# A fused attention and two-layer MLP kernel: the reciprocals of the softmax sums travel through DRAM and come back as wide rows

### What does this kernel compute?

```python
scores = scale * q @ k.T + minimum(bias, 0)      # causal, 576 x 576 per head
attn = exp(scores - max(scores))
attn = attn / (sum(attn) + 1e-9)
x = attn @ v                                     # heads side by side: 2304 x 512
h = ((x @ w1) * (x @ w2)) @ w3 @ w_out           # first MLP
...                                              # second MLP: SoLU, layer norm, w_out
```

### What was edited?

The 16 x 4 spreading transposes, ScalarE's widening and ScalarE's copy of the bank are gone. In their place TensorE transposes the reciprocals of a pair once (128 x 128, of which 8 rows are used), VectorE copies 8 x 128 of it to SBUF (`rT`), SyncE stores these 4 KB to DRAM (`store_r`), and when the store has landed, loads them back with two broadcasting transfers of 64 partitions each (`load_r`). The stores and loads stand in SyncE's program behind each pair's other loads, so `load_kb(p)` comes after `load_r(p - 2)`. The main values alternate between banks 6 and 7, and VectorE's division of pair p's main values moves from u = 1 to u = 4 of pair p + 1.

```diff
...
             nmax = sb(ph, "nmax", [P, NSTAT])
             rsum = sb(ph, "rsum", [P, 2, NSTAT])
             rsume = sb(ph, "rsume", [P, NSTAT])
-            rinv = sb(ph, "rinv", [P, NSTAT, 1])
-            rwide = sb(ph, "rwide", [P, 2 * QT, D])
+            rinv = sb(ph, "rinv", [P, P])
+            rT = sb(ph, "rT", [2 * QT, P])
             rmain = sb(ph, "rmain", [P, QT * P])
             with ExitStack() as pr:
                 rel_lo = sb(pr, "rel_lo", [32, NB, S], f32r)
...
                 store_w3o(n + 1)
             store_w3o(3)
 
+            def store_r(p):
+
+                e.wait_ge(rT_ready, p + 1)
+                e.dma_start(r_dram[p % 2].rearrange("t c n -> (t c) n"), rT[:, :]).then_inc(r_stored, 16)
+
+            def load_r(p):
+
+                e.wait_ge(r_stored, 16 * (p + 1))
+                since(e, xmain_ready, p)
+                for c in range(2):
+                    dst = rmain[64 * c:64 * c + 64, :].rearrange("p (t n) -> p t n", n=P)
+                    e.dma_start(dst, r_dram[p % 2][:, c, :].partition_broadcast(64)).then_inc(rmain_loaded, 16)
+
             def load_pair(p, par, more=True):
 
                 load_kb(p, par)
...
                     load_k(p + 2, par)
                 e.wait_ge(pv_all, p - 1)
                 load_v(p, par)
-
+                store_r(p - 1)
+                load_r(p - 1)
+
+            store_r(0)
+            load_r(0)
             for p in range(2, PAIRS - 2):
                 load_pair(p, p % 2)
                 if p % 2 == 0 and RAWS + p // 2 - 1 < NWA:
...
             load_kb(PAIRS - 1, 1)
             e.wait_ge(pv_all, PAIRS - 2)
             load_v(PAIRS - 1, 1)
+            store_r(PAIRS - 2)
+            load_r(PAIRS - 2)
+            store_r(PAIRS - 1)
+            load_r(PAIRS - 1)
             for n in range(NWA, NWA + NWO):
                 load_raw(n)
             e.wait_ge(x_ready, PAIRS)
...
                 x = POFF[NU - 1] + 4 * P
                 e.transpose(ps[:, TB + NU % 2, 0:P], prob[:, x:x + P], ident[:, :])
 
-                e.transpose(ps[:, TB + NU % 2, P:2 * P], rinv[:, NSTAT - 1, :].broadcast_to([P, P]), ident[:, :])\
+                e.transpose(ps[:, TB + NU % 2, RC:RC + P], rinv[:, :], ident[:, :])
+                e.transpose(ps[:, TB + NU % 2, P:2 * P], rinv[:, NSTAT - 1:NSTAT].broadcast_to([P, P]), ident[:, :])\
                     .then_inc(trans_done[NU], 1)
 
             def values(p, i, par, units):
...
                 for u in units:
                     e.wait_ge(pT_ready[u], p + 1)
                 if units[0] == 0:
-                    since(e, xmain_ready, p)
+                    since(e, xmain_ready, p - 1)
                     e.wait_ge(v_loaded[par], 32 * (i + 1))
                 v = vv[par]
                 blocks = ([], [])
...
                             block += P
                 for both in zip(*blocks):
                     for c, (t, j, block) in enumerate(both):
-                        mm = e.matmul(ps[64 * c:64 * c + 64, OB, P * t:P * t + P], v[:, c, j, :],
+                        mm = e.matmul(ps[64 * c:64 * c + 64, OB + par, P * t:P * t + P], v[:, c, j, :],
                                       pT[:, block:block + P], start=(j == 0), stop=(j == t))
                 if units[-1] == NU - 2:
                     mm.then_inc(pv_main, 1)
...
                 u = NU - 1
                 e.wait_ge(pT_ready[u], p + 1)
                 e.wait_ge(pT_ready[NU], p + 1)
+                e.wait_ge(rT_ready, p + 1)
                 for j in range(5):
                     for c in range(2):
                         x = PTOFF[u] + P * j + TAIL * c
                         mm = e.matmul(ps[64 * c:64 * c + 64, TOB, TOC:TOC + TAIL], vv[par][:, c, j, :],
                                       pT[:, x:x + TAIL], start=(j == 0), stop=(j == 4))
                 mm.then_inc(pv_all, 1)
-
-            def spread_rinv(p):
-
-                e.wait_ge(rwide_ready, p + 1)
-                for t in range(QT):
-                    mm = e.transpose(ps[:, RB, P * t:P * t + P],
-                                     rwide[:, 2 * t:2 * t + 2, :].rearrange("p c d -> p (c d)"), ident[:, :])
-                mm.then_inc(rinv_spread, 1)
 
             def mlp1_hidden(n, f):
 
...
                             values_tail(p - 1, 1 - par)
                         if u == NU - 1 and not more:
                             transpose_last(p)
-                            spread_rinv(p)
                         next_scores(u)
                     if u == NU - 1 and more:
                         transpose_last(p)
-                        spread_rinv(p)
                     if u == EARLY_AT:
                         values(p, i, par, EARLY_UNITS)
 
...
                 since(e, rinv_ready, p)
                 e.activation(rsume[:, :], rsum[:, par, :], ACT.Copy, bias=EPS_SUM).then_inc(rsume_ready, 1)
 
-            def widen_rinv(p):
-                e.wait_ge(rinv_ready, p + 1)
-                since(e, rinv_spread, p)
-                e.activation(rwide[:, :, :], rinv[:, 0:2 * QT, :].broadcast_to([P, 2 * QT, D]), ACT.Copy)\
-                    .then_inc(rwide_ready, 1)
-
-            def copy_rinv(p):
-                e.wait_ge(rinv_spread, p + 1)
-                since(e, xmain_ready, p)
-                e.activation(rmain[:, :], ps[:, RB, :], ACT.Copy).then_inc(rmain_ready, 1)
-
             def copy_pT(p, u):
 
                 e.wait_ge(trans_done[u], p + 1)
...
 
             def pair(p, i, par, before, more):
                 for u in range(NU):
-                    if u == 5:
-                        widen_rinv(p)
                     if u in ACT_COPIES:
                         copy_pT(p, u)
                     if u == NU - 2:
                         copy_pT(p, NU - 1)
-                    if u == NU - 1 and not more:
-                        copy_rinv(p)
                     if u < 3:
                         exps(p, par, 4 + u)
                         if u == 2:
...
                         exps(p + 1, 1 - par, u - 3)
                     else:
                         mlp1_hidden(0, u - 3)
-                    if u == NU - 1 and more:
-                        copy_rinv(p)
                     if u == 0 and not more:
 
 
...
                 e.wait_ge(trans_done[u], p + 1)
                 if u == NU:
                     e.tensor_copy(pT[:, PTOFF[NU]:PTW], ps[:, TB + NU % 2, 0:2 * P]).then_inc(pT_ready[u], 1)
+                    since(e, r_stored, 16 * p)
+                    e.tensor_copy(rT[:, :], ps[0:2 * QT, TB + NU % 2, RC:RC + P]).then_inc(rT_ready, 1)
                     return
                 w = P * BLOCKS[u]
                 e.tensor_copy(pT[:, PTOFF[u]:PTOFF[u] + w], ps[:, TB + u % 2, 0:w])\
                     .then_inc(pT_ready[u], 1)
 
-            def divide_main(p):
-
-                e.wait_ge(rmain_ready, p + 1)
+            def divide_main(p, par):
+
+                e.wait_ge(rmain_loaded, 32 * (p + 1))
                 e.wait_ge(pv_main, p + 1)
-                e.tensor_tensor(xT[:, bass.ds(p * S, QT * P)], ps[:, OB, :], rmain[:, :], ALU.mult)\
+                e.tensor_tensor(xT[:, bass.ds(p * S, QT * P)], ps[:, OB + par, :], rmain[:, :], ALU.mult)\
                     .then_inc(xmain_ready, 1)
 
             def divide_tail(p):
...
                 for u in range(NU):
                     if u == 4:
                         e.wait_ge(rsume_ready, p + 1)
-                        e.reciprocal(rinv[:, :, 0], rsume[:, :]).then_inc(rinv_ready, 1)
+                        e.reciprocal(rinv[:, 0:NSTAT], rsume[:, :]).then_inc(rinv_ready, 1)
                     if u not in ACT_COPIES and u < NU - 1:
                         copy_pT(p, u)
                     if u == 0 and before:
...
                         mlp1_hidden(0, u - 3)
                     if u == NU - 1 and more:
                         copy_pT(p, NU)
-                    if u == 1 and before:
-                        divide_main(p - 1)
+                    if u == DIVIDE_AT and before:
+                        divide_main(p - 1, 1 - par)
                     if u == 1 and not more:
                         x_split(0)
 
...
                     pair(2 * i + par, i, par, True, True)
             pair(PAIRS - 2, PAIRS // 2 - 1, 0, True, True)
             pair(PAIRS - 1, PAIRS // 2 - 1, 1, True, False)
-            divide_main(PAIRS - 1)
+            divide_main(PAIRS - 1, 1)
             divide_tail(PAIRS - 1)
             mlp1_hidden(0, 4)
 
...
```

More of the change, by code:

```diff
@@ L72, with attention_mlp @@
 OB = 6
-RB = 7
-def attention_mlp(nc, qT, kT, v_main, v_tail, s_in, w3T, w_out1, w12, w_in, w_out2, g, w3o_dram, rel_dram, out):
+RC = 3 * P
+DIVIDE_AT = 4
+def attention_mlp(nc, qT, kT, v_main, v_tail, s_in, w3T, w_out1, w12, w_in, w_out2, g, w3o_dram, rel_dram, r_dram, out):
     f32, f32r, bf16 = mybir.dt.float32, mybir.dt.float32r, mybir.dt.bfloat16
@@ L197, in attention_mlp @@
         pT_ready = sems("pT_ready", NU + 1)
```

(6 more changed lines are left out.)

### Where does the old version spend its time?

The page is one execution under the profiler, slowest core; times in us unless marked ns, Lnnn a source line. Parts: engine busy times, 40 slices in busy tenths (PEclk is TensorE's granted clock), DMA queues, the critical chain, the costliest instruction groups (busy, mean ns, idle before and its releaser), DMA issues.

```text
span 764.7 us, 12846 instructions
## 1 busy us (share of the span) xinstructions
PE 749.3 (98%) x4902; PEld 675.3 (88%) x4902; DVE 391.0 (51%) x622; ACT 284.4 (37%) x639; POOL 182.8 (24%) x177
## 2 busy tenths in 40 slices
PE   9998999999999999999999999999899999999998
PEld 8877888888888999999999999999788888888886
DVE  4875778778774321222212212124885665656653
ACT  3545676676774221222312212224123222322231
POOL 4516766665630270000000000003620000000000
PEclk9998999999999999999999999999999999999999
DMA  8695688676630060000000000000000000000001
GB/s 249 200 251 189 171 218 200 172 185 170 173 106 1 1 220 1 1 1 0 0 0 0 0 0 0 0 1 28 27 1 28 27 14 27 14 27 27 14 27 41
DMA packets 26056, 53.80 MB, mean 70 GB/s; under 512 B 5168, under 2 KB 13360, under 8 KB 26032
## 3 DMA queue, kind: packets, MB, share of 16 engines
q1 hardware_dynamic: 26032, 53.47, 24.9%
HBM read 41.19 MB, written 7.55 MB: 64 GB/s over the span
## 4 chain that ended last, share of the span: by engine, by line
PE 83%; DVE 9%; DMA 3%; SPq 2%; issue 1%; ACT 1%; POOL 1%; DVEq 0%; ACTq 0%; POOLq 0%
PE ps L678 26%; PE ps L795 13%; PE ps L770 12%; PE ps L741 12%; PE ps L603 6%; PE ps L635 4%; DVE kst L1049 2%; PE ps L779 2%; PE ps L572 2%; PE ps L573 2%; DMA w_raw<-w_out 2%; DVE wb_lo L1165 1%; DMA raw<-w 1%; PE ps L583 1%; PE ps L584 1%
## 5 line engine op out<-in xcount | busy, mean ns | idle before, releaser
L678 PE MATMUL ps<-x_hi,wa_hi 128*128 128x384 f32 x384 | 129.4, 337 | 0.8 <-DVE x_lo L1112 0.8
L678 PE MATMUL ps<-x_hi,wa_lo 128*128 128x384 f32 x384 | 129.0, 336 | 0.0
L678 PE MATMUL ps<-x_lo,wa_hi 128*128 128x384 f32 x384 | 128.9, 336 | 0.0
L1117 DVE TENSOR_TENSOR ab<-a_sb,ps 128x384 f32<-128x384 f32 x48 | 26.6, 554 | 194.2 <-ACT a_sb L893 194.2
L860 ACT ACTIVATE prob<-ps,nmax 128x128 f32<-128x128 f32 (+2 forms) x144 | 78.4, 551 | 49.3 <-DVE nmax L1083 49.3
L678 PEld LDWEIGHTS ps<-x_hi,wa_hi 128*128 128x128 f32 x384 | 72.6, 189 | 1.1 <-issue 1.0
L1083 DVE TENSOR_REDUCE nmax<-ps 128x1 f32<-128x384 f32 (+4 forms) x112 | 68.0, 620 | 10.8 <-PE ps L586 4.6
L678 PEld LDWEIGHTS ps<-x_lo,wa_hi 128*128 128x128 f32 x384 | 72.6, 189 | 0.0
L678 PEld LDWEIGHTS ps<-x_hi,wa_lo 128*128 128x128 f32 x384 | 72.5, 189 | 0.0
L893 ACT ACTIVATE a_sb<-ps 128x384 f32<-128x384 f32 x48 | 23.6, 492 | 127.2 <-PE ps L678 127.2
L603 PE MATMUL ps<-ident,prob 128*128 128x128 f32 x384 | 62.7, 286 | 6.4 <-DVE xT L1106 5.1
(11 more groups left out here) (133 smaller groups left out, 1533.7 us busy)
## 6 DMA issues: line engine op xcount, KB each, us to landing
qraw<-qT SPq DMA_DIRECT2D x32, 288.0 KB, 4.3
kraw<-kT SPq DMA_DIRECT2D x32, 288.0 KB, 4.8
kb<-kst SPq DMA_DIRECT2D x16, 288.0 KB
out<-osb SPq DMA_DIRECT2D x18, 256.0 KB, 2.0
vv<-v_main SPq DMA_DIRECT2D x16, 256.0 KB, 4.2
raw<-w SPq DMA_DIRECT2D x8, 512.0 KB, 6.7
w_raw<-w3T SPq DMA_DIRECT2D x7, 512.0 KB, 4.2
w_raw<-w_out SPq DMA_DIRECT2D x8, 256.0 KB, 4.8
```

Of the source, the lines that this page charges most:

```text
L678: mm = e.matmul(o, x[:, f, ws], y[:, k, :], start=(k == 0 and t == 0), stop=(k == KT - 1 and t == 2))
L1117: e.tensor_tensor(ab[:, f % 2, :], a_sb[:, f % 2, :], ps[:, 2 * (f % 2) + 1, 0:NT], ALU.mult)\
```

### How long did it take before?

| | before |
|---|---|
| time, median of 3 runs | 762.29 us (762.2 to 764.15) |
| the profiled execution's own time | 766.46 us |
| its span in the profile | 764.7 us |
| TensorE (PE) busy | 749.3 us, 98% of the span |
| VectorE (DVE) busy | 391.0 us, 51% |
| ScalarE (ACT) busy | 284.4 us, 37% |
| GpSimd (POOL) busy | 182.8 us, 24% |
| granted TensorE clock, mean of the span | 0.993 of full speed |

### Faster or slower?

The kernel now needs 8.0% more time.

The changed kernel takes 823.88 us (median of 4 runs, 820.39 to 825.5) where the kernel before takes 762.29 us: 1.080 times as long, with a 95% interval of 1.075 to 1.084. The profiled execution took 825.5 us with a span of 823.8 us, 59.1 us more than before.

What follows compares the result with a forecast made beforehand. The prediction took TensorE to bound the stage of the pairs: 762.3 - 5.6 for the transposes + 28 for waits for kb + 11 for weight loads ahead of kb, about 796 us, range 777 to 814.

Steps and rivals of the forecast that it cites:

- The direction: Whole kernel: chances of 0.91 for slower, 0.03 for within 0.3%, 0.06 for faster.
- the wait for kb: TensorE stands about 2 us for kb in each of 14 pairs, 28 us, plus 11 us for weight loads.
- the store landed: SyncE's store of the reciprocals was to take about 2.0 us, like that of out.
- the issues behind it: Behind the store, three issues of 0.5 us: the two broadcasts and kb's own first part.
- kb's second part landed: The landing of kb was to take about 3.5 to 4.3 us, like that of q.
- the weight load added: In six pairs a 512 KB weight load just ahead of kb adds 1.8 us each, 11 us.
- The clock: The prediction has no term for TensorE's clock; its only losses are 28 us and 11 us of waits.
- The saving of the transposes: On TensorE, three of four spreading transposes fewer save 0.35 us a pair, 5.6 us over 16 pairs.
- The small gap: On TensorE, one pair follows the other every 11.64 us with hardly a gap, so TensorE bounds the pairs.
- The way in which it could have been faster: Store and kb each land in some 1.5 us, kb comes in time, only the transposes' saving is left: 757 us.

### Why was the prediction right and wrong?

The main cause: all loads go through SyncE's queue in program order, and the change put kb of pair p (the lower halves of k and the bias rows) behind the store and the loads of pair p - 2's reciprocals. These exist only when pair p - 1 begins, and kb is wanted 6 us later. TensorE waited 41.5 us for kb in 14 pairs, and its granted clock fell to half behind ten of those waits, which cost another 18 us or more. With that hold alone on the kernel before, with constants that nobody reads, the kernel took 817.8 us. With the store and the loads of the reciprocals moved ahead of the k loads, so that no kb stands behind a store that has yet to be allowed, the waits for kb fell to 2.0 us and the time to 781.3 us. With the round trip taken out of the changed kernel, and ones in place of the reciprocals, it took 763.1 us, as the kernel before.

The prediction was 796 us, at most 814; 823.9 was measured.

**The direction, and the wait for kb: right, the size in part by luck.** The prediction took 2 us in each of 14 pairs and 1.8 us more in six of them that have a 512 KB weight load ahead of kb, 39 us in all. The trace after has 41.5 us: 1.6 us on average in eight pairs, 4.8 us in the other six. The parts were off in both directions, and that they nearly cancel is luck: the store landed in 1.2 us and not 2.0, the issues behind it took 1.95 us and not 1.5 (196.14 to 198.09 us in the pair whose wait ended at 202.22 us), kb's second part landed 4.1 us after its issue, where the prediction had 3.5 to 4.3 us (its rows show only the 4.3), and the weight load added 3.2 us and not 1.8.

**The clock: a term that was missing, and the step that failed.** The prediction treated a wait as time lost once, and took the work behind it at its old speed. After a wait of 2.37 us, which ended at 202.22 us, the windows of the changed kernel read (busy time of each engine with its instructions, then the granted clock):

```profile
202.00:204.00 2.00, 1.78 (x8) 1.78 (x9) 0.39 (x1) 0.00 (x0) 0.00 (x0) 0.56 1.03 240
204.00:206.00 2.00, 2.00 (x14) 1.68 (x14) 0.69 (x3) 1.29 (x5) 1.26 (x2) 0.50 1.01 214
206.00:208.00 2.00, 2.00 (x22) 1.88 (x18) 0.85 (x2) 1.02 (x4) 1.92 (x2) 0.50 0.42 85
208.00:210.00 2.00, 2.00 (x16) 1.64 (x13) 0.71 (x2) 0.00 (x0) 1.92 (x4) 0.74 0.00 0
```

Over 6 us of work ran at half the clock behind a stop of 2.4 us. With matmuls of zeros in the waits and nothing else altered, the clock stayed at 1.00 (from 90 to 290 us) and the kernel took 806.0 us, 17.9 us less. That is more likely too little than too much for the clock, since the zeros and the waits left beside them took about 47 us, 6 us longer than the waits they replaced. An estimate from the changed kernel's windows of 1 us: about 49 us of work between 86 and 274 us ran at 0.50, and half of it, some 25 us, is the loss.

**The saving of the transposes: not there.** The prediction said that TensorE bounds the pairs and one follows the other with hardly a gap, so that three transposes fewer save 0.35 us a pair, 5.6 us in all. Without the round trip the rest of the change took 763.1 us, the time of before within 0.3%. The small gap was the sign that was passed over. The kernel before, lines of GpSimd (POOL), VectorE and TensorE in the timeline:

```profile
172.45 1.28 POOL L467 TENSOR_TENSOR wa_lo<-raw,wa_hi 128x512 fp32r<-128x512 f32 x1
...
172.94 2.00 DVE L1049 SCALAR_TENSOR_TENSOR kst<-kraw,kst 64x1152 fp32r<-64x1152 f32 x1
...
174.98 0.42 DVE L1092 COPY pT<-ps 128x256 f32<-128x256 f32 x1
...
175.43 0.46 DVE L1106 TENSOR_TENSOR xT<-ps,pT 64x64 f32 x2
...
175.94 0.75 PEld L603 LDWEIGHTS ps<-ident,prob 128*128 128x128 f32 x7 [0.27 <-DVE xT L1106]
...
177.85 0.20 PE L586 MATMUL ps<-maskt,identb 128*128 128x64 bf16 x1
...
178.15 1.15 POOL L426 TENSOR_SCALAR kst<-kraw 128x1152 fp32r<-128x1152 f32 x1 [4.42 <-PE ps L586]
...
184.10 1.27 POOL L467 TENSOR_TENSOR wa_lo<-raw,wa_hi 128x512 fp32r<-128x512 f32 x1
```

And the changed kernel without its round trip, first GpSimd and VectorE, then TensorE:

```profile
180.22 1.27 POOL L483 TENSOR_TENSOR wa_lo<-raw,wa_hi 128x512 fp32r<-128x512 f32 x1
...
180.59 0.27 DVE L1081 COPY rT<-ps 8x128 f32<-8x128 f32 x1
180.89 1.81 DVE L1040 SCALAR_TENSOR_TENSOR kst<-kraw,kst 64x1152 fp32r<-64x1152 f32 x1
182.73 0.42 DVE L1084 COPY pT<-ps 128x256 f32<-128x256 f32 x1
183.19 0.46 DVE L1097 TENSOR_TENSOR xT<-ps,pT 64x64 f32 x2
```

```profile
172.06 0.98 PE L619 MATMUL ps<-ident,prob 128*128 128x128 f32 x7 [0.25 <-DVE xT L1097]
...
183.70 0.98 PE L619 MATMUL ps<-ident,prob 128*128 128x128 f32 x7 [0.33 <-DVE xT L1097]
```

A pair takes 11.64 us before and after (183.70 - 172.06). In both kernels TensorE's seven transposes wait until VectorE has divided the tail, a pair's last 64 rows (175.89 and 183.65 us). That division stands behind kst, a subtraction on VectorE, and kst ends 1.21 us after a subtraction of GpSimd (wa_lo) has ended: at 174.94 behind 173.73 us, and at 182.70 behind 181.49 us, and so, within 0.02 us, in nine pairs in a row of each kernel (from 126 and 122 us on). Where GpSimd stands idle, in the changed kernel, kst takes less:

```profile
211.67 1.36 DVE L1047 SCALAR_TENSOR_TENSOR kst<-kraw,kst 64x1152 fp32r<-64x1152 f32 x1
```

GpSimd's work of a pair, in turn, starts when the last of a pair's score units on TensorE has ended (178.05 us) and goes on to 185.37 us. So by these rows a pair is a ring: TensorE 2.1 us (175.95 to 178.05 us), GpSimd 7.2 us, then the rest of VectorE's kst, its copy and its division, 2.2 us. The four spreading transposes (172.05 to 172.49 us) run beside it, and so does the copy of rT in the changed kernel: taking out the first does not make the pair shorter, it makes TensorE's waits for that division longer (6.4 us in all, 5.1 us before), and the second does not make the pair longer. The equal times are measured; the ring is read from the rows, and no run took work away from GpSimd to test it.

**The sum:** 762.3 + 41.5 for the waits + 17.9 for the clock is 821.7, and 823.9 was measured. From the prediction's side: 796, 2.5 us more of waits, 17.9 us for the clock and 5.6 us of saving that did not come make 822. This is no check of the clock's part, since the 17.9 us are themselves a difference of measured times. With the estimate of 25 us the sum comes out some 5 us too high; between two stops a pair's work was shorter than 11.64 us (11.25 us at full clock in the changed kernel, from 237.28 to 248.53 us). No run separates these two.

**The way in which it could have been faster,** that the store and kb both land in some 1.5 us, came half true: the store took 1.2 us. But kb took 4.8 us from its first issue (197.43 to 202.22 us), and the saving that was to be left is not there.

### What carries over to other kernels?

Before a small transfer that waits for something late is put into a queue of loads, look at what stands behind it, and how far ahead of its use that was issued: here loads of which each was a pair ahead became late because of 4 KB. Count a wait of a few microseconds on TensorE twice, once as the wait and once as the work behind it, which may run at half the clock (here behind ten of 14 waits). And an engine that is 98% busy still may have a small wait on another engine in each round; then what it does beside that other engine's chain is free to keep and worth nothing to remove.

### What did the runs show of the hardware that was not expected?

- The granted clock can fall behind a stop as short as 1.76 us (the changed kernel, below: the stop, and a window behind it), and a longer stop did not mean a longer stretch: the clock was at 0.50 for over 6 us of work behind a stop of 2.37 us, and for 3.6 us of work behind a stop of 5.86 us.

```profile
167.61 0.33 PE L595 MATMUL ps<-kst,qhi 128*128 128x128 f32 x1 [1.76 <-DMA kb<-rel_dram]
```

```profile
169.00:170.00 1.00, 1.00 (x6) 0.97 (x5) 0.24 (x2) 0.94 (x5) 0.00 (x0) 0.50 1.04 240
```

- A store of 4 KB let the loads that wait for it go out after 1.2 us when nothing was on its way in the same queue (211.67 to 212.88 us), and after 5.4 and 6.4 us behind loads of 288 KB and more. The Trainium skill's page "DMA: Bandwidth & Descriptors", section "Queues, rings and completion order", says that each DMA engine takes the descriptors of a ring in their order; these times agree.
- VectorE's subtraction of 64 x 1152 elements (kst) took 1.36 us with GpSimd idle, 2.00 us in the kernel before and 1.81 us without the round trip. In the last two a subtraction of GpSimd had begun before it, and it ended 1.21 us after that one's end, though in the second kernel it started 0.2 us later after that one's start. It looks as if VectorE's instruction is held until GpSimd's has ended; no run tested this.
